# The mask of the last local blocks, moved from TensorE products to a VectorE addition in PSUM

### What does this kernel compute?

```python
def _attn_ref(q, k, v):                      # (4, 8, 576, 64) each, float32
    B, H, S, D = q.shape
    factor = 4
    Sd = S // factor
    scale = 1.0 / np.sqrt(D)
    ...
    q_d = q.reshape(B, H, Sd, factor, D).mean(axis=3)
    ...
    out_d = sm_attn(q_d, k_d, v_d)
    out_up = np.repeat(out_d, factor, axis=2)
    pos = np.arange(S)
    mask = np.abs(pos[:, None] - pos[None, :]) < factor
    scores = scale * np.matmul(q, k.transpose(0, 1, 3, 2))
    scores = np.where(mask, scores, -1000000000.0)
    scores = scores - np.max(scores, axis=-1, keepdims=True)
    attn = np.exp(scores)
    attn = attn / (np.sum(attn, axis=-1, keepdims=True) + 1e-09)
    out_local = np.matmul(attn, v)
    return (out_up + out_local).astype(np.float32)

# then, on x of 2304 x 512, with d_ff = 1536:
#   layer 1: (sigmoid(x @ w_gate) * (x @ w_val)) @ w_out
#   layer 2: (g * sigmoid(g) * (x @ w_val)) @ w_out, with g = x @ w_gate
```

### What was edited?

The two mask products of the last blocks (L924) go, and their score products now start the accumulation. VectorE adds the same mask, from the float32 constants and broadcast over the two heads, to the two last blocks in PSUM (116 x 2 x 122 elements) once the scores are there. Their maximum moves behind the two pooled maxima and waits on a new semaphore for the addition. The masks of the full blocks stay on TensorE.

```diff
--- before.py
+++ after.py
@@ -160,6 +160,7 @@
         ident_r = consts_r[:, 0:P]
         mask_r = consts_r[0:QB, P:].rearrange("p (m k) -> p m k", k=KB)
         ident = consts[:, 0:P]
+        mask = consts[0:QB, P:].rearrange("p (m k) -> p m k", k=KB)
         b_mat.append(sb("b_mat1", [P, 2, MATS, 2, HALF], F32R))
         h_mat = sb("h_mat", [P, RING, 2, PAIR], F32R)
         y_sum = sb("y_sum", [P, DC, PAIR])
@@ -177,6 +178,7 @@
         v_pooled = sem("v_pooled")
         scored = sem("scored")
         maxed = sem("maxed")
+        last_masked = sem("last_masked")
         biased = sem("biased")
         expd = sem("expd")
         eps_added = sem("eps_added")
@@ -712,9 +714,13 @@
 
                 dve.wait_ge(scored, 2 * u + 2)
                 banks = slice(SCORE_BANK[1][0], SCORE_BANK[1][1] + 1)
-                nc.vector.tensor_reduce(top_last[0:QB, 0:2], ps[0:QB, banks, LAST_COL:LAST_COL + KB], AX.X, ALU.max)
+                last = ps[0:QB, banks, LAST_COL:LAST_COL + KB]
+                nc.vector.tensor_tensor(last, last, mask[:, FULL:FULL + 1, :].to_broadcast([QB, 2, KB]), ALU.add
+                                        ).then_inc(last_masked, 1)
                 nc.vector.tensor_reduce(top_last[:, 2:4], ps[:, banks, POOL_COL:POOL_COL + SD], AX.X, ALU.max)
-                nc.vector.tensor_reduce(top_last[0:2 * TAIL, 4:5], tail_scores(0, 2 * TAIL), AX.X, ALU.max).then_inc(maxed, 1)
+                nc.vector.tensor_reduce(top_last[0:2 * TAIL, 4:5], tail_scores(0, 2 * TAIL), AX.X, ALU.max)
+                dve.wait_ge(last_masked, u + 1)
+                nc.vector.tensor_reduce(top_last[0:QB, 0:2], last, AX.X, ALU.max).then_inc(maxed, 1)
 
             def columns(rest):
                 return slice(LA, ROWS) if rest else slice(0, LA)
@@ -921,11 +927,9 @@
                 if not isinstance(u, int) or u > 0:
                     pe.wait_ge(expd, 2 * u)
                 for head in range(2):
-                    nc.tensor.matmul(last_scores(head), ident_r[0:QB, 0:QB], mask_r[:, FULL, :], start=True, stop=False)
-                for head in range(2):
                     rows = slice(HD * head, HD * (head + 1))
                     nc.tensor.matmul(last_scores(head), qk_in[rows, slot, 0, Q0[FULL]:Q0[FULL] + QB],
-                                     qk_in[rows, slot, 1, K0[FULL]:K0[FULL] + KB], start=False, stop=True)
+                                     qk_in[rows, slot, 1, K0[FULL]:K0[FULL] + KB], start=True, stop=True)
                 pe.wait_ge(qk_pooled, u + 1)
                 for head in range(2):
                     rows = slice(HD * head, HD * (head + 1))
```

### Where does the old version spend its time?

One profiled execution on the slowest core, in us unless ns is written; L12 is line 12 of the kernel. 1 busy time (PEld: TensorE's weight loads), 2 busy tenths in 40 slices (PEclk: granted clock), 3 DMA queues, 4 the chain that ended last, 5 costly groups with the idle time before them and its releaser, 6 DMA issues.

```text
span 959.6 us, 16325 instructions
## 1 busy us (share of the span) xinstructions
PE 951.0 (99%) x5982; PEld 911.6 (95%) x5982; DVE 718.5 (75%) x1237; ACT 334.2 (35%) x829; POOL 329.6 (34%) x298
## 2 busy tenths in 40 slices
PE   8999999999999999999999999999999999999998
PEld 5777789999999999999999999999999999999998
DVE  3788868777677677677777788787787887777776
ACT  5899964344221121121222343443221221111111
POOL 6557988997202000003001678884002000000000
PEclk9999999999999999999999999999999999999999
DMA  9487668877886555765554887667865555765552
GB/s 291 143 274 242 228 206 356 318 286 279 333 322 229 214 199 198 279 247 206 207 217 182 312 312 272 268 250 283 336 220 208 215 219 217 255 229 198 197 197 89
DMA packets 43609, 233.61 MB, mean 243 GB/s; under 512 B 4624, under 2 KB 5904, under 8 KB 34320
## 3 DMA queue, kind: packets, MB, share of 16 engines
q1 hardware_dynamic: 43536, 232.66, 65.5%
HBM read 161.86 MB, written 70.78 MB: 242 GB/s over the span
## 4 chain that ended last, share of the span: by engine, by line
PE 92%; ACT 4%; DMA 2%; POOL 1%; DVE 0%; issue 0%; SPq 0%; POOLq 0%
PE ps L1069 18%; PE ps L1071 17%; PE ps L1070 17%; PE ps L1078 10%; PE ps L1080 10%; PE ps L1079 10%; ACT p_loc L554 2%; PE ps L912 1%; DMA a_kept<-a_mat 1%; PE ps L981 1%; PE ps L948 1%; PE ps L906 1%; PE ps L968 1%; PE ps L1025 1%; PE ps L999 1%; POOL a_mat L464 0%
## 5 line engine op out<-in xcount | busy, mean ns | idle before, releaser
L1069 PE MATMUL ps<-b_mat,a_mat 128*128 128x384 f32 x1008 | 337.7, 335 | 1.6 <-POOL a_mat L464 1.3
L1070 PE MATMUL ps<-b_mat,a_mat 128*128 128x384 f32 x1008 | 336.8, 334 | 0.0
L1071 PE MATMUL ps<-b_mat,a_mat 128*128 128x384 f32 x1008 | 336.8, 334 | 0.0
L689 ACT ACTIVATE ps<-gate 128x768 f32<-128x768 f32 x72 | 58.8, 816 | 398.7 <-DVE gate L859 398.7
L1078 PE MATMUL ps<-h_mat,o_mat 128*128 128x384 f32 x576 | 192.8, 335 | 0.2 <-DVE h_mat L801 0.2
L1069 PEld LDWEIGHTS ps<-b_mat,a_mat 128*128 128x128 f32 x1008 | 189.2, 188 | 3.9 <-POOL a_mat L464 2.2
L1080 PE MATMUL ps<-h_mat,o_mat 128*128 128x384 f32 x576 | 192.5, 334 | 0.0
L1079 PE MATMUL ps<-h_mat,o_mat 128*128 128x384 f32 x576 | 192.4, 334 | 0.0
L1070 PEld LDWEIGHTS ps<-b_mat,a_mat 128*128 128x128 f32 x1008 | 189.2, 188 | 0.0
L1071 PEld LDWEIGHTS ps<-b_mat,a_mat 128*128 128x128 f32 x1008 | 189.2, 188 | 0.0
L817 DVE TENSOR_TENSOR y_sum<-ps,y_sum 128x384 f32<-128x384 f32 x240 | 132.8, 554 | 64.9 <-PE ps L1080 64.9
(11 more groups left out here) (90 smaller groups left out, 1120.5 us busy)
## 6 DMA issues: line engine op xcount, KB each, us to landing
a_mat<-a_kept SPq DMA_DIRECT2D x48, 1792.0 KB, 7.3
a_kept<-a_mat SPq DMA_DIRECT2D x24, 1792.0 KB, 7.7
o_mat<-o_kept SPq DMA_DIRECT2D x48, 512.0 KB, 7.5
a_raw<-in_w_in SPq DMA_DIRECT2D x24, 512.0 KB, 4.0
o_kept<-o_mat SPq DMA_DIRECT2D x24, 512.0 KB, 3.8
qk_in<-in_qk_t SPq DMA_DIRECT2D x16, 576.0 KB, 5.9
x_raw<-activations SPq DMA_DIRECT2D x5, 1536.0 KB, 11.7
o_raw<-in_w_out SPq DMA_DIRECT2D x24, 256.0 KB, 2.9
```

Of the source, the lines that this page charges most:

```text
L689: nc.scalar.activation(both, gate[:], ACT.Sigmoid).then_inc(sig_done, 1)
L1069: nc.tensor.matmul(dst, w[:, 0, :], x[:, 0, :], start=(c == 0), stop=False)
L1070: nc.tensor.matmul(dst, w[:, 0, :], x[:, 1, :], start=False, stop=False)
L1071: last = nc.tensor.matmul(dst, w[:, 1, :], x[:, 0, :], start=False, stop=(c == 1))
```

### What were the times without the change?

| | before |
|---|---|
| time, median of 3 runs | 956.65 us (955.89 to 960.91) |
| profiled execution: its own time, its span | 961.4 us, 959.6 us |
| mean granted TensorE clock | 0.996 |
| PE (TensorE) busy | 951.0 us, 99% |
| DVE (VectorE) busy | 718.5 us, 75% |
| ACT (ScalarE) busy | 334.2 us, 35% |
| POOL (GpSimd) busy | 329.6 us, 34% |
| share of the chain that ended last | PE 92%, ACT 4%, DMA 2%, POOL 1%, DVE 0% |

### What was expected?

TensorE was taken to bound attention from about 31 to 89 us, then ScalarE. Nine units at 0.3 us give 2.7 us at most, less about 0.7, some 2.0 off 956.65: 954.7 us, range 952.6 to 957.6.

### Faster or slower?

The edit hardly moved the run time (-0.36%).

| | before | after |
|---|---|---|
| median, 20 runs each | 958.09 us (954.25 to 970.07) | 955.21 us (953.1 to 956.88) |
| ratio after to before | | 0.9964, 95% interval 0.9952 to 0.9976 |
| profiled execution's span | 959.6 us | 951.6 us |
| VectorE busy | 718.5 us | 722.5 us |

The change makes the kernel 0.36% faster: about 3.4 us, with 2.3 to 4.6 us in the interval. The ratio leaves out one slow run of before (970.07 us), and it is not the quotient of the two medians, which would be 0.9970.

The account below looks back on a forecast made before the run.

Parts of the forecast that it names:

- step 2: Attention units at 61 and 68 us: ScalarE's activation splits keep it from following below 6.9 us, taking back about 0.7 us.
- Step 1: Units on TensorE's chain in attention: removing mask products for a VectorE addition shortens each by about 0.3 us.
- Step 3: Attention from 89.73 us: the chain is on ScalarE, so a shorter TensorE saves nothing more there.
- Step 4: Start of attention: it gives nothing sure, because its products are followed by ScalarE's exponentials.
- The other side: Sixteen attention units: the addition delays ScalarE's bias, up to 0.3 us net a unit, 961.5 us; slower by over 0.5%: 0.05.

### Why was the prediction right, and where its steps missed?

Attention runs as 16 units of two heads, 0 to 15. A unit's time is the distance between TensorE's mask products of its full scores and those of the next unit.

**The main cause.** The kernel became 0.36% faster (ratio 0.9964, 0.9952 to 0.9976, about 3.4 us) because before the change TensorE sets the pace from unit 2 to unit 10, and a unit there becomes shorter by the time of the pair of mask products: 6.54 us instead of 6.88, 0.34 us less. Two of the nine gain less (step 2); together they give 2.6 us. With the change in units 2 to 15 alone the kernel took 0.998 of before (0.9966 to 0.9995), and from unit 3 to unit 15 it needed 79.87 us instead of 82.56. With the change in units 0 and 1 alone it took 1.000 (0.9988 to 1.0013).

**The time and its sign.** The forecast was 954.7 us, a gain of some 2.0 us or 0.2%, with the likeliest outcome within 0.5%. The measured median is 955.21 us, beside 958.09 for before in the same comparison. The sign and the mechanism held; the gain was forecast somewhat small. That forecast and median are only 0.5 us apart is in part luck: the forecast started from a median of three runs, 956.65 us, 1.4 us below that of the twenty, which hides most of the gain that it lacked.

**Step 1, 0.3 us a unit: the term came out 0.34 us.** I took it lower because I expected VectorE, with its new addition, and TensorE to come out level, at 6.47 to 6.6 and 6.54 us. That step was wrong. Without the addition the units were no shorter (79.94 us from unit 3 to unit 15), and with the addition made twice they were hardly longer (80.05 us), at a time of 0.9954 of before. In that last kernel VectorE was busy without idle time, at 6.56 us a unit, and an addition moved the next instruction by 0.32 us. So with one addition it needs about 6.24 us and with none 5.92, as an estimate from these two numbers. The forecast had 6.47 and 6.06. Its error is partly in the price: it charged the 0.41 us for which a 116x244 instruction is busy, but the next instruction starts 0.32 us after it. The rest is room that the idle time before two of its instructions (0.33 and 0.49 us) did not show. The Trainium skill, "VectorE: DVE Perf Modes", section "The TRN2 errata — SBUF-src ops pay a fixed extra latency per instruction", has (N+151)/0.96 ns for a float32 tensor_tensor, an estimate of 411 ns at N = 244; the trace agrees, with 0.41 us busy. The same page's section "The DRAIN you can't avoid" adds that a next instruction that isn't held starts earlier; the trace agrees, with 0.32 us from start to start.

**Step 2, two early splits take back 0.7 us: right in kind, 0.5 us in size.** In the middle of attention ScalarE twice splits activations into two parts for the first layer, at 64.81 and 71.69 us in the profile of before (the forecast read 61 and 68 us), and can't follow TensorE there. With those two splits cut to a few columns the units that took 6.66 and 6.92 us took 6.54 us each, and the stretch from unit 3 to unit 15 fell from 79.87 to 79.36 us.

**Step 3, nothing is saved once ScalarE holds the chain: right.** From unit 11 on ScalarE sets the pace, with its exponentials and further splits. From its exponentials of unit 11 to those of unit 15 it took 27.52 us before and 27.53 after. TensorE's own marks are misleading there. It runs ahead of ScalarE at first and then waits for it: the units from 11 to 15 took 6.54, 6.66, 6.93 and 6.94 us by TensorE's marks with the change in units 2 to 15 alone, against 6.88 before, which looks like 0.45 us saved, and 0.5 us is lost again between unit 15 and ScalarE's last copy of pooled weights (17.87 us before, 18.33 to 18.40 in every kernel with the change in the late units). Neither reaches the time.

**Step 4, the start gives nothing sure: partly missed.** The reason given was that ScalarE's exponentials follow the products there. In one of eight executions, the one without the addition, the chain did run over ScalarE in unit 0. But with six more pairs of mask products in unit 0 the kernel took 1.0037 of before (1.0017 to 1.0058), so TensorE's time there can be on the path, and in four of the eight profiles the chain lies on TensorE there. In executions where TensorE is at its lower level (1.2 GHz) from 5 to about 10 us, the trace shows 0.85 us saved: 0.57 us of mask products, and the score products behind them in 0.41 us instead of 0.69. Part of that can be lost again, because the products behind then run earlier and more of them at the lower level: of 2.32 us that the six pairs put on the chain, only 1.28 were left at unit 1. In executions where TensorE has its full speed from 5 us on, it waits 0.47 us for GpSimd's pooled q and k and the start gains nothing.

**The sum, and what stays open.** Nine units, 2 to 10, at 0.34 us are 3.1 us; less 0.5 us for the early splits that is 2.6 us. The forecast had the same nine units, at 0.3 us, and 0.7 us back. With 0 to 0.85 us from the start the sum is 2.6 to 3.4 us, and the measured 3.4 us has an interval of 2.3 to 4.6 us, so the two agree. How much of it comes from the start stays open. TensorE gets its full speed early or late from execution to execution, worth several microseconds, and the eight profiles are too few to say whether that comes as often in both kernels. A later fall of the granted clock is not what sets the kernels apart: of the runs whose mean granted clock is 1.000, the median is 958.3 us before (ten runs) and 953.5 us with the addition made twice (four), on the same chip. The two layers behind attention took 828.0 to 829.6 us in eight profiled executions, in no order that follows the change.

**The other side.** The feared loop, in which a late bias holds up ScalarE's exponentials, did not close. A wait of that kind between 25 and 125 us shows once in the changed kernel, 0.38 us, behind a pause of VectorE, and five times with the addition made twice, 1.3 us in total; that kernel was no slower.

**What would mislead.** The two profiled spans differ by 8.0 us, 959.6 and 951.6. Of that, 7.2 us lie between units 0 and 3, where the two executions differ in TensorE's level, while the medians differ by 2.9 us. A gain read from two single profiles would have been more than twice too large.

### What carries over to other kernels?

Moving work off the engine that sets the pace is worth its time only in the units where that engine holds the chain; find where the chain changes engine (here ScalarE's splits) and count units up to there. Behind that point look at the second engine's marks, not the first's: the first engine's time to its own next unit can shrink there while nothing is saved. Price added work by the distance from its start to the next instruction's start, not by its busy time, and test the slack by doing the added work twice before calling two engines level. When single profiles differ by more than the medians do, cut them at marks of the program and compare stretch by stretch.

### What did the runs show of the hardware?

The point at which TensorE gets its full speed at the start differs much from execution to execution, in kernels with the same TensorE instructions up to about 7.6 us. The pair of 116x488 products at about 4.7 us and the 16 score products behind it took 1.16 and 1.98 us at the lower level (before), 0.87 and 1.10 us in after, and the ten warm-up passes 5.53 and 3.49 us. By the times of like products, full speed came at about 5 us in three executions (after, with units 0 and 1 as before, with small early splits) and at 9 to 10 us in three. It came only at about 14 us with six more pairs of mask products in unit 0 and in the profile of before, although TensorE was busy without a gap from 4.7 us: the last three of before's ten warm-up passes start 0.40 and 0.32 us apart, the earlier ones 0.64. The Trainium skill, "TensorE: Matmul & The Clock Gate", section "What's actually happening", says that the gate between 1.2 and 2.4 GHz looks at activity on a schedule of its own, which does not begin with the kernel, and that the rise therefore varies, by 0.5 us to either side. The traces agree that it varies, but with some 9 us between the earliest and the latest rise, and the measurement decides.

The record of the granted clock shows a later fall in some executions. Two stretches of before, then one of after (us, PE busy, PEld, DVE, ACT and POOL busy, granted clock, DMA share, GB/s):

```profile
20.00:25.00 5.00, 4.40 (x27) 2.86 (x25) 2.41 (x7) 4.03 (x21) 4.84 (x6) 0.61 0.69 206
25.00:30.00 5.00, 5.00 (x43) 3.72 (x43) 3.74 (x9) 3.78 (x19) 3.49 (x3) 0.71 0.00 0
```

```profile
20.00:25.00 5.00, 5.00 (x61) 3.63 (x60) 4.83 (x14) 5.00 (x26) 4.84 (x5) 1.00 0.44 157
```

TensorE had idled in both just before, 1.18 us in one piece in before and 1.72 us in after, and of the two only before fell to the lower level (0.61 as a mean of the stretch). The idle time in one piece does not decide it: behind 1.18 us the clock fell with units 0 and 1 as before too (0.80 from 15 to 20 us), behind 1.63 us without the addition (0.72 from 20 to 25 us), but not behind 1.19 us with the longer start (1.00). Where it fell, unit 2 took 9.72, 8.03 and 8.05 us. That record shows 1.00 for 5 to 10 us in before as well, where the products' own times show the lower level; the durations of like products are the safer sign at the start.
